# A linear attention, channel-mix and Fourier-mix chain: the fold of features made by GpSimd ahead of a DRAM scratch, u summed from PSUM by VectorE, folds shared out by parity

**Profile.** The page is one execution under the profiler, slowest core; times in us unless marked ns, Lnnn a source line. Parts: engine busy times, 40 slices in busy tenths (PEclk is TensorE's granted clock), DMA queues, the critical chain, the costliest instruction groups (busy, mean ns, idle before and its releaser), DMA issues.

```text
span 1753.9 us, 26118 instructions
## 1 busy us (share of the span) xinstructions
PE 1650.9 (94%) x9776; PEld 1464.0 (83%) x9776; DVE 824.7 (47%) x1338; ACT 514.9 (29%) x964; POOL 368.6 (21%) x228
## 2 busy tenths in 40 slices
PE   4799999999999998899978999999999999999998
PEld 3698989898989898899977888888888888888887
DVE  6867585848485844688863222222222213121211
ACT  3444444344444443444442111111011111111100
POOL 2232231313121315898851000000000000000000
PEclk9899999999999999887778999999999999999999
DMA  7431404031312003342233020202020202010000
GB/s 155 118 89 32 95 14 94 24 83 40 74 44 70 13 20 102 102 136 89 96 98 125 1 72 0 72 0 72 0 72 0 72 0 72 0 60 12 33 16 24
DMA packets 154067, 100.47 MB, mean 57 GB/s; under 512 B 118501, under 2 KB 127910, under 8 KB 152998
## 3 DMA queue, kind: packets, MB, share of 16 engines
q1 hardware_dynamic: 154022, 99.86, 19.9%
HBM read 71.52 MB, written 28.31 MB: 57 GB/s over the span
## 4 chain that ended last, share of the span: by engine, by line
PE 74%; DVE 12%; issue 6%; ACT 4%; POOL 2%; DMA 1%; SPq 0%; DVEq 0%; ACTq 0%; POOLq 0%
PE bank L292 23%; PE bank L293 23%; PE bank L294 23%; DVE sq_lo L1201 2%; DVE sq L1207 2%; PE bank L636 2%; DVE kmix L1169 1%; PE bank L737 1%; ACT kn L851 1%; DVE qmax L1095 1%; PE bank L727 1%; DVE kvn L1089 1%; PE bank L625 1%; ACT relu L899 1%; ACT qn L858 1%
## 5 line engine op out<-in xcount | busy, mean ns | idle before, releaser
L1418 DVE SCALAR_TENSOR_TENSOR h_lo<-bank,h_hi 128x512 fp32r<-128x512 f32 x144 | 99.6, 692 | 593.4 <-ACT h_hi L1029 593.4
L1029 ACT ACTIVATE h_hi<-bank 128x512 fp32r<-128x512 f32 x144 | 86.0, 597 | 681.4 <-PE bank L294 681.4
L292 PE MATMUL bank<-unT_hi,w_hi 128*128 128x512 f32 x576 | 228.2, 396 | 1.4 <-DVE unT_lo L1355 1.4
L293 PE MATMUL bank<-unT_lo,w_hi 128*128 128x512 f32 x576 | 227.9, 396 | 0.0
L294 PE MATMUL bank<-unT_hi,w_lo 128*128 128x512 f32 x576 | 227.6, 395 | 0.0
L292 PE MATMUL bank<-sq_hi,wv_hi 128*128 128x288 f32 x512 | 162.1, 317 | 28.1 <-DVE sq_lo L1201 26.5
L292 PE MATMUL bank<-xk_hi,wk_hi 128*128 128x288 f32 x512 | 157.5, 308 | 2.3 <-DVE sq L1207 1.4
L293 PE MATMUL bank<-sq_lo,wv_hi 128*128 128x288 f32 x512 | 152.4, 298 | 0.0
L294 PE MATMUL bank<-sq_hi,wv_lo 128*128 128x288 f32 x512 | 152.4, 298 | 0.0
L293 PE MATMUL bank<-xk_lo,wk_hi 128*128 128x288 f32 x512 | 152.2, 297 | 0.0
L294 PE MATMUL bank<-xk_hi,wk_lo 128*128 128x288 f32 x512 | 151.9, 297 | 0.0
(11 more groups left out here) (171 smaller groups left out, 3831.7 us busy)
## 6 DMA issues: line engine op xcount, KB each, us to landing
kn<-in_k SPq DMA_DIRECT2D x64, 144.0 KB, 3.1
qn<-in_q SPq DMA_DIRECT2D x64, 144.0 KB, 3.2
vn<-in_v SPq DMA_DIRECT2D x64, 144.0 KB, 3.6
x_scratch<-x2o SPq DMA_DIRECT2D x64, 144.0 KB, 1.8
x2T<-x_scratch SPq DMA_DIRECT2D x8, 1152.0 KB, 5.2
u_scratch<-ub SPq DMA_DIRECT2D x48, 192.0 KB, 2.1
un<-u_scratch SPq DMA_DIRECT2D x9, 1024.0 KB, 7.5
ures<-u_scratch SPq DMA_DIRECT2D x9, 1024.0 KB, 5.6
```

Of the source, the lines that this page charges most:

```text
L292: nc.tensor.matmul(out_, l_hi, r_hi, start=first, stop=False)
L293: nc.tensor.matmul(out_, l_hi, r_lo, start=False, stop=False)
L1029: act.activation(h_hi[:, f % RING], bank[4 + f % 2][:], ACT.Relu).then_inc(h_hi_done, 1)
L1418: dve.scalar_tensor_tensor(out=h_lo[:, f % RING], in0=bank[4 + f % 2][:], scalar=0.0, in1=h_hi[:, f % RING].bitcast(F32), op0=ALU.max, op1 ...
```

**Old kernel.**

| | us |
|---|---|
| median of three runs | 1755.2 |
| lowest, highest | 1752.16, 1755.41 |
| profiled execution, its time | 1756.52 |
| profiled execution, span on the core | 1753.9 |

**Task.**

```python
def _attn_ref(q, k, v):
    q_s = softmax(q, axis=-1); k_s = softmax(k, axis=2)      # both as exp(x - max) / (sum + 1e-9)
    kv = einsum('bhsd,bhse->bhde', k_s, v)
    return einsum('bhsd,bhde->bhse', q_s, kv)

def _moe_ref(x, mu_k, mu_r, w_k, w_v, w_r):                  # the channel mix
    x_prev = x shifted by one token
    xk = mu_k * x + (1.0 - mu_k) * x_prev
    xr = mu_r * x + (1.0 - mu_r) * x_prev
    k = maximum(xk @ w_k, 0.0)                               # 512 -> 1024
    v = k * k @ w_v                                          # 1024 -> 512
    return sigmoid(xr @ w_r) * v

def _moe2_ref(x, w_ch1, w_ch2):
    X = fft(fft(x, axis=1), axis=2)
    u = x + real(X)                                          # the Fourier stage
    un = (u - mean(u)) / sqrt(var(u) + 1e-06)
    return u + maximum(un @ w_ch1, 0.0) @ w_ch2              # the MLP, 512 -> 2048 -> 512
```

**Patch.**

- Channel mix: GpSimd adds and subtracts pairs of x2 blocks (`fold_features`) and the result goes to a second DRAM scratch, x2f. The blocks are made in the order 0, 2, 1, 3, so that the two of a pair come one after the other. x2o has four buffers (it had two), and rmix has two, in the memory of xr_lo, whose values are written over it.
- Fourier stage: the feature fold of x2 is gone; x2f is loaded as it is. VectorE makes the token fold and class folds of the even waves, GpSimd those of the odd waves, and all four g_lo.
- x is transposed into four banks, two of the six transposes beside the last `features` and four between the `tokens`. ScalarE's copy of x to SBUF is gone: VectorE makes each sum of u from x in PSUM, all six steps. u has four buffers (it had six).
- The loops of the Fourier stage take one batch per iteration (they took two).

```diff
-    by_pool = [q % JT < 2 for q in range(NT)]
+    ORDER = [0, 2, 1, 3]
+    NU = 4
...
-    x2o = sb(one, "x2o", [P, 2, HALF])
+    x2o = sb(one, "x2o", [P, NC, HALF])
+    x2f = sb(one, "x2f", [P, 2, 2, HALF])
...
-    def fold_features(e, b, par, half, d):
-        x2T_ready(e, par, half)
+    def fold_tokens(e, b, g):
+        e.wait_ge(x2fT_in, DMA * (b + 1))
+        near, far = x2fT[:, :, 0:HALF], x2fT[:, :, HALF:S]
+        after(e, odd_ready if g else even_ready, 2 * b)
+        e.tensor_tensor(ed[:, g, :, 0:HALF], near, far, ALU.subtract if g else ALU.add).then_inc(diff_done2 if g else sum_done, 1)
+
+    def fold_class(e, b, c):
+        e.wait_ge(diff_done2 if c > 1 else sum_done, b + 1)
         after(e, g_hi_done, CLS * b)
-        after(e, g_lo_done, 3 * b)
-        after(e, g_lo_first, b)
-        x = x2T[:, 1 - par]
-        e.tensor_tensor(fold[:, 2 * d:2 * d + 2, 0:S], x[:, 0:2], x[:, 2:4], ALU.subtract if d else ALU.add).then_inc(feat_done[d], 1)
...
+        after(e, g_lo_done, CLS * b - (CLS - 1 - c))
+        x = ed[:, c // 2]
...
+    def x_bank(q):
+        return bank[4 + q % 4]
...
@@ TensorE, fourier @@
             def turn_x2(q):
-                after(pe, x_copied, NT * b + (q - 1))
+                after(pe, u_added, NT * b + (q - 3 if q > 3 else q - 5 if q < 2 else q - 5))
...
                 if i % 2 == 0:
                     pe.wait_ge(g_hi_done, CLS * b + (c + 1))
-                    pe.wait_ge(g_lo_first, b + 1)
-                    if c:
-                        pe.wait_ge(g_lo_done, 3 * b + c)
+                    pe.wait_ge(g_lo_done, CLS * b + (c + 1))
...
                 else:
-                    after(pe, y_lo_done, TILES * b - (2 - i))
+                    after(pe, u_added, NT * b - (2 - i))
...
             for i in range(TILES):
                 features(i)
-                if i >= TILES - NT:
-                    turn_x2(i - (TILES - NT))
+                if i >= TILES - 2:
+                    turn_x2(i - (TILES - 2))
             for q in range(NT):
                 tokens(q)
+                if 1 <= q < NT - 1:
+                    turn_x2(q + 1)
...
@@ ScalarE, fourier @@
-            def x_copy(q):
-                act.wait_ge(x_full, NT * b + (q + 1))
-                after(act, u_stored[q], DMA * b)
-                act.copy(ub[:, q], bank[4 + q % 2][0:TOK, :]).then_inc(x_copied, 1)
...
@@ VectorE @@
-                after(dve, x2_stored[c % 2], DMA * (2 * m + c // 2) if isinstance(m, int) else (2 * DMA) * m + DMA * (c // 2))
-                dve.tensor_tensor(x2o[:, c % 2], bank[c][:, 0:HALF], gate[:, c], ALU.mult).then_inc(x2_made, 1)
+                after(dve, x2_stored[c], DMA * m)
+                after(dve, x2f_made, 2 * m - (1 - c // 2))
+                dve.tensor_tensor(x2o[:, c], bank[c][:, 0:HALF], gate[:, c], ALU.mult).then_inc(x2_made, 1)
...
             s = q % 2
             dve.wait_ge(q_copied, NT * b + (q + 1))
-            if q >= 2:
-                x = 0 if by_pool[q - 2] else 1
-                dve.wait_ge(u_added[x], ADDED[x] * b + added[q - 2])
-            else:
-                x = 0 if by_pool[q + NT - 2] else 1
-                after(dve, u_added[x], ADDED[x] * b)
+            after(dve, u_added, NT * b + (q - 1))
             dve.tensor_tensor(ds[:, s, 0], bank[pq_bank(q)][0:TOK, 0:MN], qs[:, s], ALU.subtract)
             dve.tensor_tensor(ds[:, s, 1], bank[pq_bank(q)][0:TOK, 0:MN], qs[:, s], ALU.add).then_inc(ds_ready, 1)

         def add_u(b, q):
             at, s = D // 2 + 1, q % 2
             dve.wait_ge(ds_ready, NT * b + (q + 1))
-            dve.wait_ge(x_copied, NT * b + (q + 1))
-            dve.tensor_tensor(ub[:, q, 0:at], ub[:, q, 0:at], ds[:, s, 0, 0:at], ALU.add)
-            dve.tensor_tensor(ub[:, q, at:D], ub[:, q, at:D], mirrored(ds[:, s, 1]), ALU.add).then_inc(u_added[1], 1)
+            dve.wait_ge(x_full, NT * b + (q + 1))
+            after(dve, u_stored[q % NU], DMA * u_uses(b, q))
+            x = x_bank(q)
+            dve.tensor_tensor(ub[:, q % NU, 0:at], x[0:TOK, 0:at], ds[:, s, 0, 0:at], ALU.add)
+            dve.tensor_tensor(ub[:, q % NU, at:D], x[0:TOK, at:D], mirrored(ds[:, s, 1]), ALU.add).then_inc(u_added, 1)

         def norm(n, x):
...
                 y_rest(b, i)
                 if not last:
-                    if i == 0:
-                        fold_features(dve, b + 1, 1 - par, half + par, 1)
-                    if i == 2:
-                        fold_tokens(dve, b + 1, 1)
-                    if i >= CLS:
-                        fold_class(dve, b + 1, 1, i - CLS)
+                    if i == 1:
+                        fold_tokens(dve, b + 1, 0)
+                    if i in (3, 5):
+                        fold_class(dve, b + 1, i // 2 - 1)
                 w1_chunks(i)
             for q in range(NT):
                 mix(b, q)
-                if not by_pool[q]:
-                    add_u(b, q)
-                if not last and 1 <= q < CLS:
-                    fold_lo(b + 1, q)
+                add_u(b, q)
                 w1_chunks(TILES + q)
                 if last and q in (1, 2):
                     norm(0, q - 1)
@@ -1389,11 +1379,10 @@
                 norm(0, 4)
...
@@ GpSimd @@
+        def fold_features(m):
+            for p in range(2):
+                pool.wait_ge(x2_made, 4 * m + (2 * p + 2))
+                after(pool, x2f_stored[p], DMA * m)
+                pool.tensor_tensor(x2f[:, p, 0], x2o[:, 2 * p], x2o[:, 2 * p + 1], ALU.add)
+                pool.tensor_tensor(x2f[:, p, 1], x2o[:, 2 * p], x2o[:, 2 * p + 1], ALU.subtract).then_inc(x2f_made, 1)
+
         def batch(b, beside):
+            fold_features(2 * b - 1)
             if beside:
                 q_sub(b + 1, 0)
             mixed_lo_r(b, 1)
             if beside:
                 q_sub(b + 1, 1)
             mixed_lo_k(b, 1)
+            if not beside:
+                for n in range(V_READY, V_READY + NF - 1):
+                    if n % 2:
+                        chunk_lo(n)
             second_half(b, beside)

         def second_half(b, beside):
+            fold_features(2 * b)
             if beside:
...
-                chunk_lo(n)


         def fold_lo(b, c):
             of = slice(class_at[c], class_at[c + 1])
             pool.wait_ge(g_hi_done, CLS * b + (c + 1))
             pool.tensor_tensor(g_lo[:, :, of], fold[:, :, of], g_hi[:, :, of].bitcast(F32),
-                               ALU.subtract).then_inc(g_lo_done if c else g_lo_first, 1)
-
-        def add_u(b, q):
-            at, s = D // 2 + 1, q % 2
-            pool.wait_ge(ds_ready, NT * b + (q + 1))
-            pool.wait_ge(x_copied, NT * b + (q + 1))
-            pool.tensor_tensor(ub[:, q, 0:at], ub[:, q, 0:at], ds[:, s, 0, 0:at], ALU.add)
-            pool.tensor_tensor(ub[:, q, at:D], ub[:, q, at:D], mirrored(ds[:, s, 1]), ALU.add).then_inc(u_added[0], 1)
-
-        def fourier(b, par, half, first, last):
+                               ALU.subtract).then_inc(g_lo_done, 1)
+
+        def fourier(b, first, last):
             def w1_chunks(x):
                 if first or last:
                     for n in chunk_pair(first, x):
@@ -1524,43 +1516,36 @@

             for i in range(TILES):
                 if not last:
-                    if i == 0:
-                        fold_features(pool, b + 1, 1 - par, half + par, 0)
-                    if i == 2:
-                        fold_tokens(pool, b + 1, 0)
-                    if i >= CLS:
-                        fold_class(pool, b + 1, 0, i - CLS)
+                    if i == 1:
+                        fold_tokens(pool, b + 1, 1)
+                    if i in (3, 5):
+                        fold_class(pool, b + 1, i // 2 + 1)
                 w1_chunks(i)
             for q in range(NT):
-                if by_pool[q]:
-                    add_u(b, q)
-                if not last and q == 0:
-                    fold_lo(b + 1, 0)
+                if not last and q < CLS:
+                    fold_lo(b + 1, q)
                 w1_chunks(TILES + q)

         pool.wait_ge(kmix_ready, 2 * B)
-        pool.wait_ge(rmix_ready, 2 * B)
+        pool.wait_ge(xr_lo_done, 2 * B)
         pool.memset(ed[:, :, :, HALF:HALF + 1], 0.0)
-        for d in range(2):
-            fold_features(pool, 0, 0, 0, d)
-        for d in range(2):
-            fold_tokens(pool, 0, d)
+        for g in range(2):
+            fold_tokens(pool, 0, g)
         for c in range(CLS):
-            for d in range(2):
-                fold_class(pool, 0, d, c)
+            fold_class(pool, 0, c)
+        fold_features(2 * B - 1)
         wait_full(pool, last_use("gate1", 3))
         for c in range(CLS):
             fold_lo(0, c)
         pool.wait_ge(sq_used, 2 * NF * B)
-        fourier(0, 0, 0, True, False)
-        with pool.Fori(0, B // 2 - 1) as i:
-            fourier(2 * i + 1, 1, i, False, False)
-            fourier(2 * i + 2, 0, i + 1, False, False)
```

(73 more changed lines are left out.)

121 lines of the change are left out of this document (54 added, 67 removed).

**After the run.** The kernel now needs 2.6% less time.

The kernel with the change takes 1709.8 us (median of four runs, 1709.4 to 1711.2) against 1755.3 us before on the same chip (1752.2 to 1756.7): a ratio of 0.974, 95% interval 0.973 to 0.976, or 45.5 us less. That is more than twice what was forecast, and outside the range.

The account below looks back on a forecast made before the run. The prediction took TensorE in the Fourier stage to be held by VectorE's late ds and the low clock that follows. Fourier gain, handover and the unseen: 1755 - 21 + 4 - 3 = 1735 us, 8 in 10 between 1718 and 1751.

Parts of the forecast that it names:

- the handover: At the handover GpSimd folds the last x2 before its first g_lo: 4 us of new waiting.
- the channel mix: Four x2o buffers end a wait on stores, GpSimd's additions collide with VectorE: set against each other.
- the unseen: A gain of 3 us, added for what the prediction could not see.
- The wait and the clock: Fourier batches: VectorE's g_lo delays ds, TensorE idles about 1.1 us, its clock falls to 0.50 for about 10 us.
- Half of the low clock goes, 3 us a batch: Fourier batch: the 1.1 us stall and about 2 of the low clock's 4 us go; 21 us over seven batches.
- the prediction's stated upper end: Fourier stage: at most 1.1 + 4 = 5 us gained a batch, 35 us in all.
- The budget of 19 to 20 us for VectorE: Fourier batch: mixes and sums 10 us; with eight y_lo, one token fold and two class folds 19 to 20 us.
- The strongest way to the other side: TensorE waits for VectorE in both phases, stays at the low clock; kernel 1762 us; slower given 0.08.

**Why the prediction was wrong.**

**What made the 46 us.** There are two causes. The first is where the MLP's tiles lie in SBUF: 19.7 us. The change dropped two fillers, which moved half of the MLP's tiles so that the two operands of its matmuls are no longer 128 B apart (as offsets modulo 4096 B). Moving them back by 128 B in the kernel after took it from 1709.8 to 1730.0 us, and moving them by 128 B in the kernel before, with no other edit, took it from 1754.3 to 1733.8. The second is the Fourier stage, 26.5 us: in the six middle batches TensorE no longer waits 1.05 us for VectorE, and its granted clock, which had fallen to 0.50 for 10.2 us of each, stays at 1.00.

**The term that was missing: the MLP.** This is the step that failed. The prediction's sum had terms for the Fourier stage, the handover and the channel mix, and none for the MLP, whose code is untouched. The MLP is 47% of the time, TensorE-bound, and 2.4% of it is 20 us, as much as the whole forecast. What moved it stands in the full diff: two unused allocations between the MLP's tiles are gone. With the MLP's tiles put back at the old distance the kernel took 1730.0 us, inside the range and near the 1735 forecast. That nearness is in part luck, as the Fourier stage gained 26.5 us where the forecast had 17 and 3 more for the unseen.

**The wait and the clock: right in kind, part of its cause missed, its gain sized at 60%.** The prediction said that VectorE runs g_lo before the ds that frees the banks of the products, that TensorE idles about 1.1 us and that its clock then falls to 0.50 for 10 us. That stands in the traces. It took the g_lo for an operation of 0.98 us and VectorE's amount of work for the reason. The g_lo took 2.17 us, where it takes 0.74 alone, because GpSimd's own g_lo of 1.45 us ran at the same time. With that one operation of GpSimd cut to one column and VectorE's work left whole, a middle batch went from 23.8 to 21.8 us and the kernel to 1739.4 us. With all of GpSimd's folds cut instead, the middle batches stayed at 23.8 us each (1752.6 us). The amount of work is not cleared by this: with VectorE's three g_lo cut to one column each and the collision left in place, a middle batch took 21.8 us as well (1741.8 us). The late ds has both parts, and either one shortened was worth 12.5 us over six batches. The 0.98 us is what the chain of waits gives, with "issue" behind it; the timeline of the same trace has the 2.17 us.

**"Half of the low clock goes, 3 us a batch" was too little.** A middle batch lost 5.0 us, the prediction's stated upper end. The clock was at 1.00 for 130 us on end. The budget of 19 to 20 us for VectorE was too high: it was busy for 15.0 us a batch. The 24 operations of the mixes and sums take 0.41 to 0.43 us each as forecast, but they overlap: the four of a step take 1.5 us from start to start where 1.7 were counted. The eight y_lo, the token fold and the two class folds take 6.8 us in sum, where 9 to 10 were left for them. Six middle batches gained 30.2 us where seven batches were to give 21.

**How that 30.2 us divides.** Cutting GpSimd's folds and its g_lo to a few columns in the kernel before gave 18.3 us (that run also spared GpSimd work, so it is not collisions alone). The other 11.9 us come with the change's fewer VectorE operations and its transposes between the products; these two were not separated. Giving three g_lo back to VectorE in the kernel after cost 13.2 us of the six batches (1726.8 us). In five of them one of the three took 2.2 to 2.4 us beside a token fold of GpSimd, and TensorE waited 1.0 to 1.65 us; in the sixth, which has no such fold, each took 0.75 us or less, TensorE did not wait for ds, and the batch took 19.2 us, 0.5 more than without the three. That points to the collision, and hardly to VectorE's work, though no run removed that collision alone. These are single traces, and two traces of the same Fourier code differed by 2.3 us over the six batches. Placement had no part in this: at the full clock, feature matmuls start 0.065 us apart and token matmuls 0.12 in both kernels, where no transpose comes between.

**The handover: 4 us forecast, 4.3 measured, but it did not end there.** TensorE waits 4.33 us for GpSimd's g_lo, which stands behind the fold of the last x2. The first batch then loses 3.5 us more, 7.8 in all: the loads of x2f for the second batch queue behind the last stores, and its folds come late (the chain goes from the store through a load of 7.6 us to VectorE's folds and y_lo, with TensorE idle for 2.6 and 4.1 us). The last batch gained 4.1 us, of which the prediction said nothing.

**The channel mix: set to nothing, and nothing it was.** It ends at 716.6 us in both; the 3 us for the unseen did not come from it. VectorE's wait on the stores of x2o, 30.3 us between 100 and 700 us, is gone. GpSimd's 60 new operations of 0.81 us are there, and VectorE's wait for GpSimd's xk_lo grew from 4.0 to 15.9 us, but the end of the stage did not move.

**The strongest way to the other side did not come.** It had TensorE stay at the low clock because VectorE would be late in both phases. In the middle batches VectorE was late in neither; in the first batch its y_lo was late by 2.6 and 4.1 us, and the clock was at 0.50 for 27 us from 718 to 760 us.

**What to carry to other kernels.**

When an untouched stage bound by TensorE changes its rate, compare the distance from start to start of its matmuls and the offsets of its tiles; any edit of allocations ahead of its tiles can move it, and a filler of 32 floats is a cheap test. Beside a busy GpSimd, give VectorE operations with one input in PSUM where the kernel allows it, and look in the timeline for single operations that take two or three times the length of their like: their mean in a group hides them. To test such a collision cut the other engine's operation, since cutting the victim's work leaves its wait, and cut the victim's work in a run of its own, as both can matter.

**What the runs showed of the hardware.**

- A matmul of 128x512 f32 from fp32r operands starts 0.227 us after the one ahead where the SBUF offsets of its two operands differ by 0 or by 256 B (modulo 4096), and 0.233 us where they differ by 128 B. (With both operands of the w2c products moved by 128 B it was 0.229.) Nothing waits in the profile; the busy share is the same, and the mean length goes from 389 to 395 ns. Two kernels, each in both placements, show it with 20 us over an MLP of 804. It shows in windows where GpSimd has nothing to do and DMA moves nothing. Other distances were not tried, and why the chip does so stays open. The Trainium skill's page "SBUF — State Buffer", section "SBUF: two separate sides", states that on the engines' side only the port pair shared by VectorE and GpSimd causes contention; this loss does not speak against it, as it came and went with the distance between TensorE's own two operands, with the other engines' work the same.
- A subtraction of four elements in each partition, both inputs in SBUF, took VectorE 1.56 us when one of GpSimd's of 1.46 us ran beside it, and 0.15 us alone. An addition of 257 columns took VectorE 1.25 us on average with both inputs in SBUF and 0.42 us with one in PSUM, both beside a busy GpSimd; with GpSimd's folds and g_lo cut to a few columns the ones with both inputs in SBUF took 0.42 to 0.57 us.
- The length of TensorE's wait alone does not tell whether the clock falls. In the kernel before a wait of 1.05 us went with 10.2 us at 1.2 GHz in each of the six middle batches (in a second trace of the same Fourier code, waits of 1.0 to 1.1 us went with 10.2 us in three of them and, with a second wait of 0.7 to 0.8 us behind, with 6.8 us in the other three); with g_lo given back to VectorE in the kernel after, waits of 1.0 us and more went with a fall in two batches of five; waits of 0.6 us for ds went with one in some batches and not in others; and beside waits of 0.5 to 0.95 us for a load the clock stayed at 2.4 GHz for 130 us.
